# Gated scan and two mixture-of-experts layers: matmuls of no use while TensorE waits for a layer's first rows, and the second layer's block counting on TensorE

### What is the reference?

```python
# gated scan: x (2, 5056, 256)
f = lower_bound + (1 - lower_bound) * sigmoid(f_logit)
h = f[:, t] * h + (1 - f[:, t]) * x[:, t]          # y[:, t] = h, for each t

# layer 1: N = 10112 tokens, D = 256, E = 8 experts, F = 1024; at most N // E tokens for an expert
for idx in argsort(-(x @ w_gate).flatten()):        # greedy: the largest logits first
    ...                                             # a token takes an expert that still has room
out[mask] = relu(x[mask] @ w1[e]) @ w2[e]

# layer 2: each token goes to its largest logit's expert, no limit
out[mask] = gate_w * sigmoid(x @ w_output_gate)[mask, e] * (relu(x[mask] @ w1[e]) @ w2[e])
```

### What does the change do?

`idle_work(n)` issues n matmuls of 128x128 by 128x256 in bfloat16 into a PSUM bank that nobody reads and that the next real matmul starts anew. It is called with 28 ahead of the wait for layer 1's first gather, with 112 ahead of the wait for layer 2's lists and first gather, and with 12 between each layer's first transposes and its first block. In the second layer TensorE no longer goes through `moe_loops`: it counts blocks in a register of its own, and reads `fulls` of this expert and the end of the next one in every block, between matmuls of `hidden`. VectorE clears one more word of `starts`, which the last expert's blocks read. The other engines' loops stay as they were.

```diff
--- before.py
+++ after.py
@@ -272,7 +272,7 @@
         first8 = sb("first8", [P, E])
         adj8 = sb("adj8", [P, E])
         fulls = sb("fulls", [P, E], I32)
-        starts = sb("starts", [P, E + 1], I32)
+        starts = sb("starts", [P, E + 2], I32)
 
         pay_next = sb("pay_next", [P, NB, PAY])
         pay_cur = sb("pay_cur", [P, NB, PAY])
@@ -463,7 +463,7 @@
             return nc.s_assert_within(value, least, most_,
                                       skip_runtime_bounds_check_because="the branch and the shapes bound it")
 
-        def moe_loops(eng, which, body, at_expert=None, piece=None, halves=False):
+        def moe_loops(eng, which, body, at_expert=None, piece=None):
 
 
             with eng.Fori(0, E // 2) as pair:
@@ -497,10 +497,8 @@
                         if at_expert:
                             at_expert(e + ws + E, ws)
                         blocks = known(b1 - b0, 1, BLOCKS2)
-                        full = eng.value_load(fulls[0:1, bass.ds(e + ws, 1)], min_val=0, max_val=BLOCKS2) if halves else None
                         with eng.Fori(0, blocks) as i:
-                            body(known(b0 + i, 0, BLOCKS2 - 1), ws, (lambda: (i, full)) if halves else
-                                 (lambda: split_if(lambda: split(i, 4, PIECES // 4))))
+                            body(known(b0 + i, 0, BLOCKS2 - 1), ws, lambda: split_if(lambda: split(i, 4, PIECES // 4)))
                         if piece:
                             def rest():
                                 with eng.If(blocks < PIECES // 4):
@@ -1003,20 +1001,37 @@
             def weights_in(n, ws):
                 apart(pe, s_split, n * PIECES + PIECES)
 
+            def idle_work(n):
+                for _ in range(n):
+                    nc.tensor.matmul(h_ps[0][:, 0:D], ones_bf[:], worse_bf[:, 0:D // E, :].rearrange("p t e -> p (t e)"),
+                                     start=True, stop=True)
+
             for m in (m1, m2):
                 pe.sem_inc(m["z"], NB)
+            idle_work(28)
             turn_rows(m1, 0)
+            idle_work(12)
             moe_loops(pe, 1, first, weights_in)
             pe.wait_ge(m1["xlo"], BLOCKS1 + 1)
             turn_z(BLOCKS1)
             logits_z(BLOCKS1)
             places_z(BLOCKS1)
 
-            def second(g, ws, split):
+            m_block = pe.alloc_register("pe_block")
+            m_from = pe.alloc_register("pe_from")
+            m_to = pe.alloc_register("pe_to")
+            m_next = pe.alloc_register("pe_next")
+            m_full = pe.alloc_register("pe_full")
+
+            def second(g, ws, e, i):
                 pe.wait_ge(m2["xlo"], g + 1)
-                hidden(m2, g, ws, range(FC))
+                hidden(m2, g, ws, range(0, 3))
+                pe.reg_load(m_full, fulls[0:1, bass.ds(e, 1)])
+                hidden(m2, g, ws, range(3, 5))
+                pe.reg_load(m_next, starts[0:1, bass.ds(e + 2, 1)])
+                hidden(m2, g, ws, range(5, FC))
                 turn_rows(m2, g + 1)
-                i, full = split()
+                full = pe.snap(m_full)
                 with pe.If(i < full):
                     down(m2, g, ws, [(0, 1)])
                     pe.sem_inc(s_free, 1)
@@ -1026,10 +1041,24 @@
                                      start=True, stop=True).then_inc(m2["z"], 1)
                     pe.sem_inc(s_free, 1)
                 down(m2, g, ws, [(1, 0)])
-
+                pe.reg_add(m_block, m_block, 1)
+
+            idle_work(112)
             pe.wait_ge(s_inv2, 1)
+            pe.reg_mov(m_block, 0)
+            pe.reg_mov(m_to, 0)
+            pe.reg_load(m_next, starts[0:1, 1:2])
             turn_rows(m2, 0)
-            moe_loops(pe, 2, second, weights_in, halves=True)
+            idle_work(12)
+            with pe.Fori(0, E // 2) as pair:
+                for ws in range(2):
+                    e = pair * 2 + ws
+                    weights_in(e + E, ws)
+                    pe.reg_mov(m_from, m_to)
+                    pe.reg_mov(m_to, m_next)
+                    b0, b1 = pe.snap(m_from), pe.snap(m_to)
+                    with pe.Fori(0, known(b1 - b0, 1, BLOCKS2)) as i:
+                        second(pe.snap(m_block), ws, e, i)
 
         @block.vector
         def _(dve):
@@ -1492,7 +1521,8 @@
             one(v.tensor_copy(blocks_f[:], blocks_i[:])).wait()
             one(v.tensor_scalar(blocks_f[:], blocks_f[:], 1.0, None, ALU.max)).wait()
             one(v.tensor_tensor_scan(blocks_to[:], ones_s[:, 0:E], blocks_f[:], 0.0, ALU.mult, ALU.add))
-            one(v.memset(starts[:, 0:1], 0)).wait()
+            one(v.memset(starts[:, 0:1], 0))
+            one(v.memset(starts[:, E + 1:E + 2], 0)).wait()
             one(v.tensor_copy(starts[:, 1:E + 1], blocks_to[:]))
             one(v.tensor_tensor(first8[:], blocks_to[:], blocks_f[:], ALU.subtract)).wait()
 

```

### Where does the old version spend its time?

One profiled execution on the slowest core, in us unless ns is written; L12 is line 12 of the kernel. 1 busy time (PEld: TensorE's weight loads), 2 busy tenths in 40 slices (PEclk: granted clock), 3 DMA queues, 4 the chain that ended last, 5 costly groups with the idle time before them and its releaser, 6 DMA issues.

```text
span 1362.1 us, 34797 instructions
## 1 busy us (share of the span) xinstructions
PE 1218.7 (89%) x10168; PEld 1197.2 (88%) x10169; DVE 807.2 (59%) x2523; ACT 556.5 (41%) x1378; POOL 424.0 (31%) x511
## 2 busy tenths in 40 slices
PE   6986453789999999999999995999999999999996
PEld 6885343779999999999999984999999999999996
DVE  7997777947666666676666754443534455443332
ACT  3443222025335434453454432544544555444442
POOL 1002000013443434334334342333334334343333
PEclk9996666569999999999999996999999999999998
DMA  8994100001312223121313141331311331311111
GB/s 250 294 293 155 62 0 0 0 24 39 101 45 94 78 69 100 43 97 47 101 39 108 31 108 48 103 109 43 102 47 44 104 103 40 104 47 42 45 47 40
DMA packets 72452, 110.50 MB, mean 81 GB/s; under 512 B 10446, under 2 KB 57297, under 8 KB 72434
## 3 DMA queue, kind: packets, MB, share of 16 engines
q1 hardware_dynamic: 43090, 54.82, 12.1%
q0 software_dynamic: 18624, 44.60, 11.1%
q10 hardware_dynamic: 10720, 10.88, 2.5%
HBM read 78.34 MB, written 33.37 MB: 82 GB/s over the span
## 4 chain that ended last, share of the span: by engine, by line
PE 76%; DVE 10%; issue 7%; DMA 4%; POOL 1%; ACT 1%; DVEq 1%; POOLq 0%; ACTq 0%; SPq 0%
PE wide L957 30%; PE bank L945 25%; PE wide_a L945 8%; PE bank L936 3%; PE bank L922 3%; PE wide_a L974 2%; DVE state L1102 2%; DMA rows<-z_rows,idx 2%; DVE feed L1089 2%; DVE x_in L1149 1%; PE wide_a L967 1%; DMA z_rows<-z 1%; DVE worse_bf L1142 1%; DVE best L1141 1%; DMA rows<-y_rows,idx 1%
## 5 line engine op out<-in xcount | busy, mean ns | idle before, releaser
L1378 DVE SCALAR_TENSOR_TENSOR h_lo<-bank,h_hi 128x256 fp32r<-128x256 f32 x510 | 207.1, 423 | 380.8 <-ACT h_hi L707 370.4
L957 PE MATMUL wide<-w_hi,h_hi 128*128 128x256 f32 x1304 | 369.1, 283 | 0.0
L957 PE MATMUL wide<-w_lo,h_hi 128*128 128x256 f32 x1304 | 361.8, 277 | 0.0
L957 PE MATMUL wide<-w_hi,h_lo 128*128 128x256 f32 x1304 | 361.7, 277 | 0.0
L945 PE MATMUL bank<-x_hi,w_hi 128*128 128x256 f32 x1020 | 293.0, 287 | 10.8 <-issue 7.4
L945 PE MATMUL bank<-x_hi,w_lo 128*128 128x256 f32 x1020 | 285.4, 280 | 0.0
L945 PE MATMUL bank<-x_lo,w_hi 128*128 128x256 f32 x1020 | 285.2, 280 | 0.0
L707 ACT ACTIVATE h_hi<-bank 128x256 fp32r<-128x256 f32 x510 | 190.5, 384 | 201.5 <-PE bank L945 182.2
L957 PEld LDWEIGHTS wide<-w_hi,h_lo 128*128 128x128 f32 x1304 | 245.7, 188 | 0.0
L957 PEld LDWEIGHTS wide<-w_lo,h_hi 128*128 128x128 f32 x1304 | 245.4, 188 | 0.0
L957 PEld LDWEIGHTS wide<-w_hi,h_hi 128*128 128x128 f32 x1304 | 245.1, 188 | 0.1
(11 more groups left out here) (222 smaller groups left out, 1953.9 us busy)
## 6 DMA issues: line engine op xcount, KB each, us to landing
w_raw<-in_moe_w_dram SPq DMA_DIRECT2D x32, 1024.0 KB, 7.7
z_rows<-z POOLq DMA_DIRECT2D x40, 260.0 KB, 2.9
f_in<-in_f_logit_dram SPq DMA_DIRECT2D x19, 512.0 KB, 5.5
x_in<-in_x_dram SPq DMA_DIRECT2D x19, 512.0 KB, 6.1
y_rows<-y_tok ACTq DMA_DIRECT2D x19, 512.0 KB, 3.9
rows<-z_rows,idx POOLq DMA_INDIRECT x92
out_dram<-o_rows,token_id POOLq DMA_INDIRECT x90, 2.5
rows<-y_rows,idx POOLq DMA_INDIRECT x82
```

Source lines behind the costliest of these rows:

```text
L957: last = nc.tensor.matmul(z_ps[s][:, 0:D], hs[:, k, s * P:(s + 1) * P], w2_of(w, ws, k), start=(k == 0 and n == 0), stop=(k == FC - 1 and ...
L1378: v.scalar_tensor_tensor(out=h_lo[:, k, :], in0=h_ps[k % HB][:, 0:NB * P], scalar=0.0, in1=h_hi[:, k, :].bitcast(F32), op0=ALU.max, op1=AL ...
```

### How fast was the old version?

| | us |
|---|---|
| median of 3 runs | 1364.18 |
| the profiled execution | 1363.67 |
| its span | 1362.1 |
| TensorE matmul busy | 1218.7 (89% of the span) |
| last matmul of the lists (L922) ends, first transpose of layer 1 starts | 280.06, 285.25 |
| places of layer 1's last block (L982), first transpose of layer 2 | 818.34, 832.45 |
| granted clock, 270 to 289 us | 0.50 |
| granted clock, 289 to 294 us, and 294 to 299 us | 0.54, 1.00 |
| granted clock, 817 to 819 us, and 819 to 821 us | 1.00, 0.56 |
| granted clock, 822 to 838 us, and 844 to 850 us | 0.50, 1.00 |

### What happened to the run time?

The kernel now needs 0.59% less time.

The changed kernel takes 1358.6 us (median of 6 runs, 1354.96 to 1360.7), the kernel before 1365.47 us beside it (median of 6, 1363.79 to 1366.47). The ratio is 0.9941, with a 95% interval of 0.9924 to 0.9959: 8 us less by the ratio, between 5.6 and 10.4. The two medians lie 6.9 us apart. The forecast was 10.1 us less. The profiled execution took 1360.7 us, its span 1359.1 us.

A forecast was written before the change was run, and what follows sets the result against it. TensorE was taken to bound the kernel from each layer's first block on, keeping what it gains. The terms 2.1 + 2.0 + 6.5 - 0.5 = 10.1 us less gave 1354.0 us, range 1350.5 to 1362.0 us.

The forecast's parts named there:

- Layer 1's start: Layer 1's first block: full clock returns 2.7 us on 24 matmuls, less about a microsecond of held-back transposes; 2.1 us net.
- Layer 2's start: Layer 2's first block: full clock gives about 2.6 us; 112 matmuls may overrun the 13.9 us gap; 2.0 us net.
- The seven boundaries: Layer 2's expert boundaries: TensorE idles 7.4 us over three register loads; moving them between queued matmuls returns 6.5 us.
- Gathers that were just late: TensorE's waits for gathers that were just late take back 0.5 us of the gain.
- The way to the other side: Loads in some 44 layer 2 blocks empty TensorE's queue, 88 times, costing 31 us: 1385 us; slower given 0.11.

The follow-up runs named there:

- a second comparison: The changed kernel itself, unaltered, measured again against the kernel before: 1359.63 us against 1365.87 us, ratio 0.9948 (0.9929 to 0.9968).

### Why was the prediction right on the total and wrong on its largest term?

**The outcome's main cause is the clock at the two starts, not the counting.** The kernel takes 8 us less by the ratio of the runs (5.6 to 10.4), and 7.1 us less (4.4 to 9.7) in a second comparison. With the matmuls of no use alone it takes 4.4 us less (2.9 to 5.7); with TensorE's own counting alone 1.8 us less (0.3 to 3.3). The forecast of 10.1 us less lies inside the first interval, but that is luck: 6.5 of its 10.1 us were to come from the counting, while both starts gave more than it took for them.

**Layer 1's start: right in kind, under-sized.** The prediction took 2.1 us net: 2.7 us from the clock, less a delay, since 28 matmuls at the lower clock would run past the landing of the gather. From the copy that ends the lists (it starts at 280.08 us before and at 282.80 after) to the second block's transposes (296.33 and 296.08 us) it is 16.25 us before and 13.28 us after: 3.0 us. The first 24 matmuls returned 2.4 us (5.49 to 3.10) and not 2.7, since the first 18 of them, behind a wait, take 2.39 us at the full clock where the prediction put 2.12. No delay came: the granted clock was 0.50 from 285 to 286 us and 0.97 from 286 to 287, so that the work of no use ended before the rows were there, and TensorE still waited 0.5 us for the gather. The transposes gained as well, 1.13 to 0.68 us, which the prediction had left out for this layer. The clock had not been lost in this gap: it was 0.50 from 270 us on, while TensorE was busy with the lists.

**Layer 2's start: right, and partly the counting's.** 2.0 us were forecast. From the places of layer 1's last block to the second block's transposes it is 24.93 us before (818.34 to 843.27) and 22.28 us after (817.62 to 839.90): 2.65 us. The 112 matmuls take 13.91 us, those from 819 to 821 us at a clock of 0.50, and end at 831.76 us, 14.1 us behind those places, which is when the gather lands in the kernel before as well: they fit. With the matmuls of no use alone the stretch takes 23.21 us, 1.7 us less than before, and with the counting alone 24.72 us, 0.2 us less. So 0.9 of the 2.65 us come only with both. With the matmuls of no use alone the first real matmul came 0.93 us after its operands were ready; where TensorE counts as well it came 0.13 us after. In the program three register loads stand at that place, behind 12 matmuls of no use, and the counting takes them away.

The clock of the kernel before fell in this gap, when TensorE had nothing to do:

```profile
832.45 1.09 PE L936 MATMUL bank<-ident,rows 128*128 128x128 f32 x4 [13.87 <-DMA rows<-z_rows,z_at]
```

The Trainium skill, "TensorE: Matmul & The Clock Gate", section "Loop structure matters more than you think", states that a long wait for a DMA between the matmuls of a loop drops TensorE's clock, while a copy out of PSUM does not. The trace of before agrees on the wait, though it stands ahead of a loop here: 13.87 us for a gather, with a granted clock of 1.00 from 817 to 819 us and 0.50 from 822 to 838.

**The seven boundaries: the step that failed.** The prediction read 7.4 us of waits put down to issue, saw that TensorE's three loads stood there, at seven of layer 2's changes from one expert to the next, and took 6.5 us for their removal, since TensorE alone bounds the kernel and keeps what it gains. At these boundaries it does not. After the change the waits are 6.9 us in one traced run and 7.1 in another, seven times, four chunks into the block. ScalarE makes the same kind of loads at the same boundary, and they begin only once its last copy of the expert is done, which itself waits for the last matmul. From that copy to its first relu of the next expert 1.95 to 2.56 us passed in the changed kernel, and 0.92 to 1.41 us with ScalarE's loads moved too. VectorE can take the low half of the hidden values only behind that relu, and TensorE, with four banks for these values, stops at the fifth chunk. In the kernel before both engines' loads ran side by side, and ScalarE's stretch was as long, 1.95 to 2.55 us: TensorE's wait came first and hid it. Four kernels without any matmul of no use show it. Waits at the boundaries: 7.4 us before, 7.0 with TensorE's loads moved, 7.5 with ScalarE's moved, 0.5 with both. Times against before: 1.8 us less with TensorE's moved, 2.0 us with ScalarE's, 9.5 us with both. Added to the changed kernel, ScalarE's edit took another 9.75 us away (1359.63 to 1349.88 us). So the term of the prediction was there, and even a little larger, but two engines held it and the change freed one.

**Gathers that were just late: of that size, with no cause shown.** 0.5 us was forecast against the change; the waits for them went from 2.6 to 3.4 us in the changed kernel and to 3.1 in a second trace of it. They were 3.3 us in one trace with only ScalarE's loads moved, and 2.1 and 2.3 us in the two fastest kernels, so they do not simply grow as TensorE gets faster.

**The way to the other side did not come.** Two loads in each of TensorE's blocks could have emptied its queue, 88 times. From 840 us on TensorE's waits show none besides the seven boundaries and four late gathers, and the shortest full blocks take 11.34 us in both kernels. The prediction was right that a load between queued matmuls is hidden. The Trainium skill, "Advanced Engine Details and Errata", section "Engine Queue Depths", gives TensorE's queue a depth of 64 and ScalarE's one of 8; the traces agree that TensorE has matmuls queued while it loads, and no run here measures a depth.

**Between the traces and the times.** The terms that the traces show come to 3.0 + 2.65 + 0.5 - 0.8 = 5.3 us (the two starts, the waits at the boundaries, the late gathers), just below the measured 5.6 to 10.4 us. From the end of the lists to the last matmul the changed kernel took 5.7 us less in one trace (1069.6 to 1063.9 us) and 7.1 in another; with the matmuls of no use alone it was 4.3 us less, with TensorE's counting alone 0.7. The scan and the search ahead of it, which no edit touched, ended between 280.1 and 283.6 us in the traced runs. What else, if anything, is in the difference stays open.

### What carries over to other kernels?

When an engine stands idle at a boundary over its own issue, ask of every other engine in the same chain when it could start its first work behind that boundary, as if the first engine were free. Two equal stalls beside each other show as one, and take both edits before either pays: here 1.8 and 2.0 us alone, 9.5 us together. A long known wait ahead of dense matmuls can be filled with matmuls of no use, if they end before what is waited for arrives: here the 28 ended 0.5 us ahead of it and the 112 just with it. And register loads belong between queued work, not behind the last of it, on every engine of the chain.

### What did the runs show of the hardware?

- A TensorE that is shown busy throughout can stand at the lower clock. From 270 to 280 us of the kernel before it worked on one-hot matmuls in float32 without a gap, at a granted clock of 0.50. In the changed kernel the bfloat16 matmuls of no use followed at 282.8 us; the clock was 0.50 from 285 to 286 us and 0.97 from 286 to 287. What made the difference was not tried.
- At a granted clock shown as 1.00, 18 matmuls took 2.04 us in some blocks and 2.12 us in others, so that a whole block took 11.34 or 11.75 us. Behind the seven first blocks of an expert the next one was wide four times in the kernel before, and four times with both engines' loads moved and nearly no wait there, so the waits are not shown to be the cause. What sets the step was not tried.
